# Experts' first product with the weights held in TensorE and the rows streaming

## The chip, the cores and the metric

The kernel runs on one core of a Trainium2 chip. The metric is the device time of one execution in microseconds, the median of the runs shown. All data are float32.

## The reference

Three blocks follow each other. The change is in the third, a mixture of experts on x (2304 tokens of 512):

```
for b in range(B):
    prev_e = -1
    for s in range(S):
        fresh_e = int(np.argmax(logits[b, s]))
        e = fresh_e if s == 0 or local_gate[b, s] < 0.5 else (prev_e if prev_e >= 0 else fresh_e)
        prev_e = e
        p = softmax(logits[b, s])
        h = np.maximum(x[b, s] @ w1[e], 0.0)      # w1: 8 experts of 512 x 1024
        out[b, s] = p[e] * (h @ w2[e])            # w2: 8 experts of 1024 x 512
```

Before it come an attention with only the 32 largest scores of each row kept, and a gated feed-forward block (keys, squares, values, a sigmoid) on its output. Neither is touched.

## The kernel before, in words

One program per engine, each written out in order, with semaphores between them. Attention and the second block are interleaved by a schedule that is worked out when the kernel is built; they end at about 810 us. Then VectorE and TensorE build routing tables (the tokens sorted by expert, in tiles of 128 tokens of one expert each; up to 25 tiles, of which those past the last used one are skipped at run time), and the last stage computes the tiles.

The last stage is a program of 25 tiles: five written out (t = 0 to 4), then a loop over i = 1 to 4 whose body holds five more, u = 0 to 4, each under a test `used > t`. Per tile:

- GpSimd gathers 128 rows into XG[:, u] with an indirect DMA (L619), five tiles ahead, and scatters the results Y[:, u] with another (L626). Five row buffers, one for each u.
- TensorE turns the rows with four transposes into PTR2 (L1205, `x_transposes`), a tile ahead except at u = 0; ScalarE evicts them to XGT (L779).
- TensorE computes H = x @ w1 in two halves of 512 columns, `hidden(h)` at L1220: the row block XGT[:, c, :] is the stationary operand, 512 columns of weights stream; four chunks of the contraction add up in bank PS[:, h].
- ScalarE (half 0, L788) and VectorE (half 1, L973) evict with ReLU to HX. TensorE turns HX in four transposes a half (`turn(h)`, L1230) into PTR; ScalarE (L790) and VectorE (L975) evict to HT.
- TensorE computes Y = H @ w2, `output` at L1236: HT[:, f, :] stationary, 512 columns of weights streaming, eight chunks into one bank. ScalarE scales and evicts it to Y (L796).

Weights lie in BIG, three slots of an expert each. SyncE loads them (L471, L473) once an expert three back is done, and announces each with w_ready; TensorE waits for w_ready at the tile's start (L1244). The slot and the expert of a tile come from the table ROWI by register loads (L1209, L1210), so weights in BIG have addresses that only registers hold. The order on TensorE is written out by hand at L1244 to L1262: the second half's product is split around the first half's turn, and the output product around the second's, so that evictions are covered.

X1T and XM are buffers of the second block and not in use in the last stage. The second block's products (L1102, L1099) hold weights stationary and stream up to 192 rows.

Of the kernel before, what the change touches and what calls it, by code (L numbers as in the profile page):

```python
# [13 lines left out]
DM = H * D  # L14
FF = 1024
E = 8
# [4 lines left out]
DC = DM // 128  # L21
FC = FF // 128
# [208 lines left out]
TILE = 128  # L231
ETILES = NT // TILE + E - 1
WSLOTS = 3
UNROLL = 5
# [22 lines left out]
def build(nc, q, k, v, mu_k, mu_r, w_k, w_v, w_r, w_gate, w_local, w1, w2, consts, out):  # L257
# [8 lines left out]
    with ctx:  # L266
# [6 lines left out]
        def sem(name):  # L273
            return ctx.enter_context(nc.semaphore(name))
# [92 lines left out]

        XG = MIXBUF[:, 0:UNROLL * DM].rearrange("p (u d) -> p u d", u=UNROLL)
        Y = MIXBUF[:, UNROLL * DM:2 * UNROLL * DM].rearrange("p (u d) -> p u d", u=UNROLL)
        HX = MIXBUF[:, 2 * UNROLL * DM:2 * UNROLL * DM + FF].rearrange("p (h f) -> p h f", h=2)  # L370
        HT = MIXBUF[:, 2 * UNROLL * DM + FF:2 * UNROLL * DM + 2 * FF].rearrange("p (f x) -> p f x", f=FC)
        XGT = MIXBUF[:, 2 * UNROLL * DM + 2 * FF:2 * UNROLL * DM + 2 * FF + DM].rearrange("p (c x) -> p c x", c=DC)
        RT = sb("RT", [128, UNROLL, 2], i32)


# [13 lines left out]
        gathered = [sem(f"gathered{u}") for u in range(UNROLL)]  # L389
        scattered = [sem(f"scattered{u}") for u in range(UNROLL)]  # L390
        rt_done, xt_done, xgt_ready, h_done = sem("rt_done"), sem("xt_done"), sem("xgt_ready"), sem("h_done")
        hx_act, hx_dve, ht_done, ht_act, ht_dve = sem("hx_act"), sem("hx_dve"), sem("ht_done"), sem("ht_act"), sem("ht_dve")
        tile_done, y_done = sem("tile_done"), sem("y_done")
        held = {n: sem(f"held_{n}") for n in ("pe", "dve", "pool")}
        row_stored = [sem(f"row_stored{i}") for i in range(2)]
# [1 line left out]
        def wait(eng, s, value):  # L397

            if not isinstance(value, int) or value > 0:
                eng.wait_ge(s, value)  # L400
# [241 lines left out]
        def _(act):  # L642
# [126 lines left out]


            act.wait_ge(route, ROUTE["tables"])
            act.sem_inc(hx_act, 1)
            act.sem_inc(y_done, 2)

            def xgt(t):
# [5 lines left out]
            def expert_tile(t, i, u):  # L781
                if u == 0:
                    xgt(t)
                def compute():

                    wait(act, h_done, 2 * t + 1)
                    wait(act, ht_done, 2 * t - 1)
                    nc.scalar.activation(HX[:, 0, :], PS[:, 0, :], ACT.Relu).then_inc(hx_act, 1)  # L788
                    wait(act, ht_done, 2 * t + 1)
                    nc.scalar.activation(HT[:, 0:FC // 2, :], PTR[:, 0, :].rearrange("p (f x) -> p f x", x=TILE), ACT.Copy).then_inc(ht_act, 1)  # L790
                    if u < UNROLL - 1:
                        xgt(t + 1)

                    wait(act, tile_done, t + 2)
                    wait(act, scattered[u], 16 * i)
                    nc.scalar.activation(Y[:, u, :], PY[u % 3][:, :], ACT.Copy, scale=RT[:, u, 1:2].bitcast(f32)).then_inc(y_done, 1)  # L796

                if isinstance(t, int):
                    compute()
                    return  # L800
                with act.If(used > t):
                    compute()
                with act.Else():

                    wait(act, y_done, t + 2)
                    wait(act, xgt_ready, t + 1)
                    act.sem_inc(hx_act, 1)
                    act.sem_inc(ht_act, 1)
                    if u < UNROLL - 1:
                        act.sem_inc(xgt_ready, 1)  # L810
                    act.sem_inc(y_done, 1)
# [9 lines left out]
        def _(dve):  # L821
# [142 lines left out]
            link(nc.vector.tensor_copy(TAB[:, :, 1].bitcast(f32), PTR2[:, ETILES:2 * ETILES]), "list")  # L964


            dve.sem_inc(hx_dve, 1)

            def expert_tile(t):
                def compute():  # L970
                    wait(dve, h_done, 2 * t + 2)
                    wait(dve, ht_done, 2 * t)
                    nc.vector.tensor_scalar(HX[:, 1, :], PS[:, 1, :], 0.0, None, ALU.max).then_inc(hx_dve, 1)  # L973
                    wait(dve, ht_done, 2 * t + 2)
                    nc.vector.tensor_copy(HT[:, FC // 2:FC, :], PTR[:, 1, :].rearrange("p (f x) -> p f x", x=TILE)).then_inc(ht_dve, 1)  # L975

                if isinstance(t, int):
                    compute()
                    return
                with dve.If(used > t):  # L980
                    compute()
                with dve.Else():

                    wait(dve, ht_dve, t)
                    dve.sem_inc(hx_dve, 1)
                    dve.sem_inc(ht_dve, 1)

            for u in range(UNROLL):
# [7 lines left out]
        def _(pe):  # L996
# [209 lines left out]
                last.then_inc(xt_done, 1)  # L1206

            def expert_tile(t, i, u):
                expert = pe.value_load(ROWI[0:1, bass.ds(t, 1)], min_val=0, max_val=E - 1)  # L1209
                slot = pe.value_load(ROWI[0:1, bass.ds(t + ETILES, 1)], min_val=0, max_val=WSLOTS - 1)  # L1210

                def weight(at, n):
                    return BIG[:, bass.ds(slot * WEXP + at, n)]

                def hidden(h, chunks):

                    if chunks[0] == 0:
                        wait(pe, (hx_act, hx_dve)[h], t + 1)
                    for c in chunks:
                        last = nc.tensor.matmul(PS[:, h, :], XGT[:, c, :], weight(c * FF + h * 512, 512),  # L1220
                                                start=(c == 0), stop=(c == DC - 1))
                    if chunks[-1] == DC - 1:
                        last.then_inc(h_done, 1)

                def turn(h):

                    wait(pe, (hx_act, hx_dve)[h], t + 2)
                    wait(pe, (ht_act, ht_dve)[h], t)
                    for f in range(FC // 2):
                        last = nc.tensor.transpose(PTR[:, h, f * 128:(f + 1) * 128], HX[:, h, f * 128:(f + 1) * 128], ident)  # L1230
                    last.then_inc(ht_done, 1)

                def output(fs):

# [6 lines left out]
                    x_transposes(t, i, u)  # L1241

                def compute():
                    wait(pe, w_ready, expert + 1)  # L1244
                    wait(pe, xgt_ready, t + 1)
                    hidden(0, [0, 1, 2, 3])
                    hidden(1, [0, 1])

                    turn(0)
                    hidden(1, [2, 3])  # L1250
                    if u < UNROLL - 1:
                        x_transposes(t + 1, i, u + 1)
                    wait(pe, ht_act, t + 1)
                    wait(pe, y_done, t + 1)
                    output([0, 1])

                    turn(1)
                    output([2, 3])
                    wait(pe, ht_dve, t + 1)
                    last = output([4, 5, 6, 7])  # L1260
                    last.then_inc(tile_done, 1)
# [7 lines left out]
                with pe.Else():  # L1269

                    wait(pe, y_done, t + 2)
                    if u < UNROLL - 1:
                        pe.sem_inc(xt_done, 1)
                    pe.sem_inc(h_done, 2)
                    pe.sem_inc(ht_done, 2)
                    pe.sem_inc(tile_done, 1)

            for u in range(UNROLL):
# [52 lines left out]
```

## Time and profile before

| | us |
|---|---|
| median of 3 runs | 1203.28 (1203.15 to 1204.09) |
| profiled execution, its own time | 1202.12 |
| span of its profile, first to last instruction | 1200.3 |
| TensorE busy | 1112.6 (93%) |
| VectorE busy | 758.3 (63%) |
| ScalarE busy | 553.0 (46%) |
| GpSimd busy | 436.7 (36%) |
| mean granted clock of TensorE | 0.959 |

The busy shares are averages over stages with different limits: VectorE's work is nearly all in the attention. Of a product in float32 the profile shows two records, each with its weight load on a line of its own (PEld). A record's duration goes on while the next has begun, so the pace is read from the starts of a row of records and not from their mean duration. "[1.00 <-ACT WMIX L779]" behind a row of the timeline is the idle time ahead of it and what ended it. Names are those of the tensor that holds a view: HX, HT, XG, XGT and Y are in WMIX, PS, PTR and PTR2 in SIX, all weights of the experts in BIG.

### The profile page before, as it was taken

What the parts mean: (1) busy time and instruction counts of PE and PEld (TensorE: products, weight loads), DVE (VectorE), ACT (ScalarE), POOL (GpSimd) and SP (SyncE); (2) the same over time, 40 slices, a digit from 0 to 9 for tenths busy, and PEclk for the clock granted to TensorE, in tenths of its full rate; (3) what the DMA queues carried; (4) which work ended last, traced back from release to release, by engine and by line L of the source; (5) the groups of instructions that cost most, each with busy time, mean ns of one, the idle gap of its engine ahead of it and who ended that gap; (6) DMA issues with size and microseconds to landing.
All of it is one profiled execution on the core that took longest, in us unless ns stands there. A gap on an engine that the chain in (4) does not pass through costs nothing.

```text
span 1200.3 us, 23810 instructions
## 1 busy us (share of the span) xinstructions
PE 1112.6 (93%) x9036; PEld 863.2 (72%) x9037; DVE 758.3 (63%) x1624; ACT 553.0 (46%) x921; POOL 436.7 (36%) x561
## 2 busy tenths in 40 slices
PE   5999999899999999999999999975799999999996
PEld 4888898788888888888898899973444444444442
DVE  6999999999999989999999795005100000000000
ACT  3656766766666666666676466220111111111111
POOL 1235555555454455455555356220211111111111
PEclk9899999999999899999999799985899999999998
DMA  6810100200010200000000000009241714411010
GB/s 139 255 37 10 36 8 13 69 19 18 20 28 13 65 5 21 15 8 8 15 1 2 14 2 8 16 24 398 61 168 48 290 35 175 173 35 35 34 35 4
DMA packets 81744, 70.96 MB, mean 59 GB/s; under 512 B 61991, under 2 KB 61991, under 8 KB 81642
## 3 DMA queue, kind: packets, MB, share of 16 engines
q1 hardware_dynamic: 77586, 58.26, 15.5%
q0 software_dynamic: 4000, 11.28, 2.8%
q8 instruction: 69, 1.13, 0.4%
q14 instruction: 33, 0.27, 0.1%
q10 hardware_dynamic: 56, 0.02, 0.0%
HBM read 60.08 MB, written 11.27 MB: 59 GB/s over the span
## 4 chain that ended last, share of the span: by engine, by line
PE 79%; DVE 5%; ACT 5%; SPq 4%; issue 4%; POOL 1%; DMA 1%; ACTq 0%; POOLq 0%; DVEq 0%
PE PM L1102 16%; PE SIX L1220 13%; PE PM L1236 10%; PE PM L1099 10%; PE SIX L1054 7%; PE SIX L1040 5%; PE SIX L1025 5%; PE PM L1132 5%; PE SIX L1236 2%; DVE TOP L842 2%; DVE BIG L851 2%; PE SIX L1230 2%; SPq L432 1%; PE PM L1117 1%; SPq L431 1%
## 5 line engine op out<-in xcount | busy, mean ns | idle before, releaser
L842 DVE MAX8 TOP<-BIG 128x8 f32<-128x576 f32 x576 | 405.5, 744 | 21.0 <-ACT BIG L660 20.8
L851 DVE MATCH_REPLACE8 BIG<-TOP,BIG 128x576 f32<-128x576 f32 x432 | 316.7, 739 | 0.0
L515 POOL TENSOR_TENSOR P<-BIG,P 128x576 f32<-128x576 f32 x144 | 202.8, 1432 | 83.8 <-ACT P L649 83.4
L1102 PE MATMUL PM<-XM,WMIX 128*128 128x128 f32 (+3 forms) x1632 | 217.5, 290 | 8.0 <-POOL XM L550 4.2
L1102 PEld LDWEIGHTS PM<-XM,WMIX 128*128 128x128 f32 x1632 | 204.7, 195 | 11.4 <-issue 4.3
L973 DVE TENSOR_SCALAR WMIX<-SIX 128x512 f32<-128x512 f32 x22 | 15.2, 691 | 270.5 <-PE SIX L1220 270.5
L1220 PE MATMUL SIX<-BIG,WMIX 128*128 x352 | 160.3, 598 | 5.5 <-ACT WMIX L779 4.7
L1099 PE MATMUL PM<-KSQ,WMIX 128*128 128x128 f32 (+3 forms) x1088 | 143.8, 288 | 0.1
L1099 PEld LDWEIGHTS PM<-KSQ,WMIX 128*128 128x128 f32 x1088 | 136.2, 194 | 1.4 <-ACT XROW L726 0.2
L1236 PE MATMUL PM<-BIG,WMIX 128*128 x288 | 129.5, 592 | 0.0
L1220 PEld LDWEIGHTS SIX<-BIG,WMIX 128*128 128x128 f32 x352 | 65.4, 192 | 78.9 <-issue 78.9
L660 ACT ACTIVATE BIG<-SIX 128x1152 f32<-128x1152 f32 x72 | 81.5, 1132 | 83.1 <-PE SIX L1025 74.8
L649 ACT ACTIVATE P<-BIG,NB 128x576 f32<-128x576 f32 x144 | 103.1, 766 | 11.1 <-DVE NB L828 11.1
L654 ACT ACTIVATE P<-P,NB 128x576 f32<-128x576 f32 x144 | 105.6, 770 | 0.0
L626 POOL DMA_INDIRECT out<-WMIX,RT x25 | 25.3, 1012 | 219.9 <-ACT WMIX L796 204.9
L1054 PE MATMUL SIX<-BIG 128*64 128x65 f32 x2880 | 102.8, 227 | 0.0
L1054 PEld LDWEIGHTS SIX<-BIG 128*64 128x64 f32 x2880 | 92.6, 140 | 9.9 <-issue 3.7
L550 POOL TENSOR_TENSOR XM<-MT,XT 128x128 f32<-128x128 f32 (+3 forms) x136 | 56.8, 449 | 95.2 <-ACT MT L686 95.2
L1236 PEld LDWEIGHTS PM<-BIG,WMIX 128*128 128x128 f32 x288 | 52.2, 190 | 53.6 <-issue 53.6
L1132 PE MATMUL PM<-C 128*128 128x128 f32 x554 | 78.0, 296 | 12.7 <-ACT BIG L694 8.6
L1025 PE MATMUL SIX<-BIG 64*128 64x64 f32 (+1 forms) x512 | 87.8, 457 | 0.8 <-ACT BIG L697 0.8
L666 ACT ACTIVATE BIG<-SIX 128x1152 f32<-128x1152 f32 x72 | 81.4, 1130 | 6.4 <-PE SIX L1041 6.4
(127 smaller groups left out, 1052.1 us busy)
## 6 DMA issues: line engine op xcount, KB each, us to landing
BIG<-in_moe_w SPq DMA_DIRECT2D x16, 2048.0 KB, 13.2
x_rows<-XROW SPq DMA_DIRECT2D x24, 192.0 KB, 2.0
BIG<-in_k SPq DMA_DIRECT2D x32, 128.0 KB, 2.4
BIG<-in_q SPq DMA_DIRECT2D x32, 128.0 KB, 2.5
BIG<-in_v SPq DMA_DIRECT2D x32, 128.0 KB, 2.4
WMIX<-in_moe_w_k SPq DMA_DIRECT2D x1, 2048.0 KB, 8.5
WMIX<-in_moe_w_v SPq DMA_DIRECT2D x1, 2048.0 KB, 15.3
WMIX<-in_moe_w_r SPq DMA_DIRECT2D x1, 1024.0 KB, 10.6
```

The source lines that it names most:

```text
L515: nc.gpsimd.tensor_tensor(P[n % 2][:, t, :], SC[n % 3][:, t, :], P[n % 2][:, t, :], ALU.subtract).then_inc(sub_done, 1)
L649: nc.scalar.activation(P[n % 2][:, t, :], SC[n % 3][:, t, :], ACT.Relu, bias=NB[:, n % 2, t, 1:2], scale=-HUGE).then_inc(relu_done, 1)
L654: nc.scalar.activation(P[n % 2][:, t, :], P[n % 2][:, t, :], ACT.Exp, bias=NB[:, n % 2, t, 0:1]).then_inc(exp_done, 1)
L842: nc.vector.max(TOP[:, n % 2, t, 8 * r:8 * r + 8], src[:, t, :]).then_inc(top, 1)
L851: nc.vector.match_replace(WK[:, t, :], TOP[:, n % 2, t, 8 * r:8 * r + 8], src[:, t, :], NEG).then_inc(top, 1)
L1025: last = nc.tensor.matmul(o, qt[:, 128 * c:128 * (c + 1)], kt, start=True, stop=True)
L1054: last = nc.tensor.matmul(PO[rows, t, :], PT[:, FULL * t + x if x < FULL else 2 * FULL, rows], V[b % 2][:, head_of(n, t, half), x, :], sta ...
L1099: last = nc.tensor.matmul(o, wv[:, c, f * 128:(f + 1) * 128], KSQ[:, c, 0:n], start=(c == 0), stop=(c == FC - 1))
L1102: last = nc.tensor.matmul(o, (wk if kind == "k" else wr)[:, c, f * 128:(f + 1) * 128], XM[:, at % 2, "kr".index(kind), c, 0:n], start=(c = ...
L1132: nc.tensor.matmul(PM[(j + 1) % 2][:, 0:128], ident, C[:, 0:128], start=True, stop=True)
L1220: last = nc.tensor.matmul(PS[:, h, :], XGT[:, c, :], weight(c * FF + h * 512, 512), start=(c == 0), stop=(c == DC - 1))
L1236: last = nc.tensor.matmul(PY[u % 3][:, :], HT[:, f, :], weight(DC * FF + f * DM, DM), start=(f == 0), stop=(f == FC - 1))
```

## The change

The first product's operands change places: 128x128 blocks of w1 are stationary and the 128 rows of XGT stream, so each block of the result is already H turned, 128 of F by 128 rows. It lands in PS[:, h] as four blocks of 128 columns; ScalarE and VectorE evict with ReLU straight to HT. HX, the transposes `turn(h)` and the semaphores hx_act, hx_dve and ht_done go. VectorE copies each half of a tile's w1 (four chunks of 512) from its slot in BIG to a fixed place, W1S[0] in X1T and W1S[1] in XM, one tile ahead, after its own eviction; it reads the expert and the slot by register loads and waits for w_ready, TensorE waits for w1_copied. TensorE no longer reads the expert. The order on TensorE is now: `hidden(0)`, `hidden(1)`, the next tile's row transposes, `output` without a break.

```diff
--- before.py
+++ after.py
@@ -367,9 +367,10 @@
 
         XG = MIXBUF[:, 0:UNROLL * DM].rearrange("p (u d) -> p u d", u=UNROLL)
         Y = MIXBUF[:, UNROLL * DM:2 * UNROLL * DM].rearrange("p (u d) -> p u d", u=UNROLL)
-        HX = MIXBUF[:, 2 * UNROLL * DM:2 * UNROLL * DM + FF].rearrange("p (h f) -> p h f", h=2)
-        HT = MIXBUF[:, 2 * UNROLL * DM + FF:2 * UNROLL * DM + 2 * FF].rearrange("p (f x) -> p f x", f=FC)
-        XGT = MIXBUF[:, 2 * UNROLL * DM + 2 * FF:2 * UNROLL * DM + 2 * FF + DM].rearrange("p (c x) -> p c x", c=DC)
+        HT = MIXBUF[:, 2 * UNROLL * DM:2 * UNROLL * DM + FF].rearrange("p (f x) -> p f x", f=FC)
+        XGT = MIXBUF[:, 2 * UNROLL * DM + FF:2 * UNROLL * DM + FF + DM].rearrange("p (c x) -> p c x", c=DC)
+        W1S = [t[:, 0:DC * 512].rearrange("p (c f) -> p c f", c=DC)
+               for t in (X1T.rearrange("p c s -> p (c s)"), XM.rearrange("p n w c s -> p (n w c s)"))]
         RT = sb("RT", [128, UNROLL, 2], i32)
 
 
@@ -389,7 +390,7 @@
         gathered = [sem(f"gathered{u}") for u in range(UNROLL)]
         scattered = [sem(f"scattered{u}") for u in range(UNROLL)]
         rt_done, xt_done, xgt_ready, h_done = sem("rt_done"), sem("xt_done"), sem("xgt_ready"), sem("h_done")
-        hx_act, hx_dve, ht_done, ht_act, ht_dve = sem("hx_act"), sem("hx_dve"), sem("ht_done"), sem("ht_act"), sem("ht_dve")
+        w1_copied, ht_act, ht_dve = sem("w1_copied"), sem("ht_act"), sem("ht_dve")
         tile_done, y_done = sem("tile_done"), sem("y_done")
         held = {n: sem(f"held_{n}") for n in ("pe", "dve", "pool")}
         row_stored = [sem(f"row_stored{i}") for i in range(2)]
@@ -769,7 +770,6 @@
 
 
             act.wait_ge(route, ROUTE["tables"])
-            act.sem_inc(hx_act, 1)
             act.sem_inc(y_done, 2)
 
             def xgt(t):
@@ -784,10 +784,7 @@
                 def compute():
 
                     wait(act, h_done, 2 * t + 1)
-                    wait(act, ht_done, 2 * t - 1)
-                    nc.scalar.activation(HX[:, 0, :], PS[:, 0, :], ACT.Relu).then_inc(hx_act, 1)
-                    wait(act, ht_done, 2 * t + 1)
-                    nc.scalar.activation(HT[:, 0:FC // 2, :], PTR[:, 0, :].rearrange("p (f x) -> p f x", x=TILE), ACT.Copy).then_inc(ht_act, 1)
+                    nc.scalar.activation(HT[:, 0:FC // 2, :], PS[:, 0, :].rearrange("p (f x) -> p f x", x=TILE), ACT.Relu).then_inc(ht_act, 1)
                     if u < UNROLL - 1:
                         xgt(t + 1)
 
@@ -804,7 +801,6 @@
 
                     wait(act, y_done, t + 2)
                     wait(act, xgt_ready, t + 1)
-                    act.sem_inc(hx_act, 1)
                     act.sem_inc(ht_act, 1)
                     if u < UNROLL - 1:
                         act.sem_inc(xgt_ready, 1)
@@ -964,15 +960,23 @@
             link(nc.vector.tensor_copy(TAB[:, :, 1].bitcast(f32), PTR2[:, ETILES:2 * ETILES]), "list")
 
 
-            dve.sem_inc(hx_dve, 1)
+            def copy_w1(t):
+
+                expert = dve.value_load(ROWI[0:1, bass.ds(t, 1)], min_val=0, max_val=E - 1)
+                slot = dve.value_load(ROWI[0:1, bass.ds(t + ETILES, 1)], min_val=0, max_val=WSLOTS - 1)
+                first = BIG[:, bass.ds(slot * WEXP, DC * FF)].rearrange("p (c f) -> p c f", c=DC)
+                wait(dve, w_ready, expert + 1)
+                for h in range(2):
+                    nc.vector.tensor_copy(W1S[h], first[:, :, h * 512:(h + 1) * 512]).then_inc(w1_copied, 1)
+
+            copy_w1(0)
 
             def expert_tile(t):
                 def compute():
                     wait(dve, h_done, 2 * t + 2)
-                    wait(dve, ht_done, 2 * t)
-                    nc.vector.tensor_scalar(HX[:, 1, :], PS[:, 1, :], 0.0, None, ALU.max).then_inc(hx_dve, 1)
-                    wait(dve, ht_done, 2 * t + 2)
-                    nc.vector.tensor_copy(HT[:, FC // 2:FC, :], PTR[:, 1, :].rearrange("p (f x) -> p f x", x=TILE)).then_inc(ht_dve, 1)
+                    nc.vector.tensor_scalar(HT[:, FC // 2:FC, :], PS[:, 1, :].rearrange("p (f x) -> p f x", x=TILE), 0.0, None,
+                                            ALU.max).then_inc(ht_dve, 1)
+                    copy_w1(t + 1)
 
                 if isinstance(t, int):
                     compute()
@@ -982,7 +986,6 @@
                 with dve.Else():
 
                     wait(dve, ht_dve, t)
-                    dve.sem_inc(hx_dve, 1)
                     dve.sem_inc(ht_dve, 1)
 
             for u in range(UNROLL):
@@ -1206,29 +1209,20 @@
                 last.then_inc(xt_done, 1)
 
             def expert_tile(t, i, u):
-                expert = pe.value_load(ROWI[0:1, bass.ds(t, 1)], min_val=0, max_val=E - 1)
                 slot = pe.value_load(ROWI[0:1, bass.ds(t + ETILES, 1)], min_val=0, max_val=WSLOTS - 1)
 
                 def weight(at, n):
                     return BIG[:, bass.ds(slot * WEXP + at, n)]
 
-                def hidden(h, chunks):
-
-                    if chunks[0] == 0:
-                        wait(pe, (hx_act, hx_dve)[h], t + 1)
-                    for c in chunks:
-                        last = nc.tensor.matmul(PS[:, h, :], XGT[:, c, :], weight(c * FF + h * 512, 512),
-                                                start=(c == 0), stop=(c == DC - 1))
-                    if chunks[-1] == DC - 1:
-                        last.then_inc(h_done, 1)
-
-                def turn(h):
-
-                    wait(pe, (hx_act, hx_dve)[h], t + 2)
+                def hidden(h):
+
+                    wait(pe, w1_copied, 2 * t + h + 1)
                     wait(pe, (ht_act, ht_dve)[h], t)
                     for f in range(FC // 2):
-                        last = nc.tensor.transpose(PTR[:, h, f * 128:(f + 1) * 128], HX[:, h, f * 128:(f + 1) * 128], ident)
-                    last.then_inc(ht_done, 1)
+                        for c in range(DC):
+                            last = nc.tensor.matmul(PS[:, h, f * TILE:(f + 1) * TILE], W1S[h][:, c, f * 128:(f + 1) * 128], XGT[:, c, :],
+                                                    start=(c == 0), stop=(c == DC - 1))
+                    last.then_inc(h_done, 1)
 
                 def output(fs):
 
@@ -1241,21 +1235,14 @@
                     x_transposes(t, i, u)
 
                 def compute():
-                    wait(pe, w_ready, expert + 1)
                     wait(pe, xgt_ready, t + 1)
-                    hidden(0, [0, 1, 2, 3])
-                    hidden(1, [0, 1])
-
-                    turn(0)
-                    hidden(1, [2, 3])
+                    hidden(0)
+                    hidden(1)
                     if u < UNROLL - 1:
                         x_transposes(t + 1, i, u + 1)
                     wait(pe, ht_act, t + 1)
                     wait(pe, y_done, t + 1)
-                    output([0, 1])
-
-                    turn(1)
-                    output([2, 3])
+                    output([0, 1, 2, 3])
                     wait(pe, ht_dve, t + 1)
                     last = output([4, 5, 6, 7])
                     last.then_inc(tile_done, 1)
@@ -1272,7 +1259,6 @@
                     if u < UNROLL - 1:
                         pe.sem_inc(xt_done, 1)
                     pe.sem_inc(h_done, 2)
-                    pe.sem_inc(ht_done, 2)
                     pe.sem_inc(tile_done, 1)
 
             for u in range(UNROLL):
```

## Rows read from the trace of the kernel before

**Rows 1.** Stretches: us, then busy us (records) of PE, PEld, DVE, ACT, POOL; PEclk, DMA share, GB/s.

```profile
800.00:850.00 50.00, 27.30 (x170) 20.65 (x168) 20.75 (x48) 2.42 (x7) 4.90 (x8) 0.66 0.72 269
850.80:926.00 75.20, 75.20 (x214) 36.12 (x215) 6.92 (x10) 11.11 (x18) 10.90 (x15) 0.98 0.26 92
927.00:1001.00 74.00, 72.32 (x214) 34.87 (x213) 6.92 (x10) 12.39 (x20) 10.97 (x15) 1.00 0.40 144
```

**Rows 2.** Who waited for whom, 900 to 1200 us: total us, times, longest.

```profile
DVE WMIX L973 <- PE SIX L1220: 231.0, 19, 14.1
...
PE SIX L1220 <- ACT WMIX L779: 4.7, 4, 1.7
```

**Rows 3.** Timeline at a group's start (u = 0): start us, us, engine, line, records.

```profile
1004.65 0.69 ACT L796 ACTIVATE WMIX<-PM,RT 128x512 f32<-128x512 f32 x1 [8.51 <-PE PM L1236]
...
1005.24 0.59 ACT L779 ACTIVATE WMIX<-SIX 128x512 f32<-128x512 f32 x1
...
1005.97 5.41 PE L1220 MATMUL SIX<-BIG,WMIX 128*128 x12 [1.00 <-ACT WMIX L779]
```

**Rows 4.** Timeline of TensorE over one tile's period.

```profile
1015.53 0.60 PE L1230 MATMUL SIX<-C,WMIX 128*128 128x128 f32 x4
1015.96 5.32 PE L1236 MATMUL PM<-BIG,WMIX 128*128 x12
...
1030.58 0.60 PE L1230 MATMUL SIX<-C,WMIX 128*128 128x128 f32 x4
```

**Rows 5.** Groups by form, 930 to 1200 us: busy us, mean ns of one, idle before.

```profile
L1236 PE MATMUL PM<-BIG,WMIX 128*128 x224 | 100.8, 592 | 0.0
...
L1230 PE MATMUL SIX<-C,WMIX 128*128 128x128 f32 x136 | 20.4, 273 | 0.0
...
L788 ACT ACTIVATE WMIX<-SIX 128x512 f32<-128x512 f32 x17 | 10.1, 597 | 51.5 <-PE SIX L1220 51.5
```

**Rows 6.** The page: costliest groups, and a DMA issue with us to landing.

```profile
L1102 PEld LDWEIGHTS PM<-XM,WMIX 128*128 128x128 f32 x1632 | 204.7, 195 | 11.4 <-issue 4.3
L973 DVE TENSOR_SCALAR WMIX<-SIX 128x512 f32<-128x512 f32 x22 | 15.2, 691 | 270.5 <-PE SIX L1220 270.5
...
x_rows<-XROW SPq DMA_DIRECT2D x24, 192.0 KB, 2.0
```

**Rows 7.** Timeline of TensorE in the second block's stage.

```profile
526.91 3.74 PE L1102 MATMUL PM<-XM,WMIX 128*128 128x128 f32 x32
530.58 1.39 PE L1054 MATMUL SIX<-BIG 128*64 128x65 f32 x40
```

**Rows 8.** Timeline where the last stage starts.

```profile
837.97 5.49 PE L1194 MATMUL SIX<-WMIX 96*128 96x50 f32 x48
...
845.15 1.21 POOL L619 DMA_INDIRECT WMIX<-x_rows,RT  x1 [0.93 <-POOL RT L615]
...
848.82 1.11 PE L1205 MATMUL SIX<-C,WMIX 128*128 128x128 f32 x4 [5.36 <-DMA WMIX<-x_rows,RT]
...
850.77 6.90 PE L1220 MATMUL SIX<-BIG,WMIX 128*128 x12 [0.84 <-issue]
```

**Rows 9.** Groups by form of VectorE, 795 to 860 us, operands in SBUF.

```profile
L951 DVE TENSOR_TENSOR WMIX<-PLC,C 96x768 f32<-96x768 f32 x4 | 3.8, 955 | 0.1
...
L911 DVE SCALAR_TENSOR_TENSOR WMIX<-WMIX 4x576 f32<-4x576 f32 x1 | 0.7, 747 | 0.0
L910 DVE TENSOR_SCALAR WMIX<-WMIX 4x576 f32<-4x576 f32 x1 | 0.4, 448 | 0.0
```

**Rows 10.** Line L471, the load of w1 of an expert, eight issues.

```profile
DMA to landing us min/median/max: 7.9/8.6/20.9
```

**Rows 11.** DMA queues (packets, MB, share), 850 to 1003 us; then all of 1003 to 1200.

```profile
q8 instruction: 5, 0.08, 0.2%
...
q1 hardware_dynamic: 3136, 8.39, 11.7%
q0 software_dynamic: 2160, 5.81, 8.7%
```

## The prediction

> **What bounds the kernel now.** I cut the span into stretches first. The change touches only the last stage, the experts' tiles, so the question is what sets the pace there. In the stretches that follow the first product TensorE is busy for 75.2 of 75.2 us, then 72.3 of 74, at a granted clock of 0.98 and 1.00 (1.00 is the upper level, 2.4 GHz). VectorE works 7 us of each, ScalarE 11 to 12, GpSimd 11, and the DMA engines 26 to 40% [rows 1]. The chain of waits says the same from the other side: VectorE waits 231 us for the first product, while TensorE waits only 4.7 us in all, four times, for ScalarE's XGT eviction L779 [rows 2]. Those are the starts of a group of five tiles, where the eviction of Y (0.69) and that of XGT (0.59) stand in a row between the transposes and the first product [rows 3]. So in this stage a microsecond off TensorE's stream is a microsecond off the run, and one off any other engine is worth nothing.
>
> Second, TensorE's stream within a tile, from the timeline [rows 4]. A float32 product shows as two records. Twelve 512-column records take 5.32 us, the last of them 0.59 [rows 4, 5], so they start (5.32-0.59)/11 = 0.430 us apart; four transposes take 0.60, the last 0.27: 0.109 us apart. One period, from 1015.53 to 1030.58, is 15.05 us. 32 x 0.430 + 12 x 0.109 = 13.76 + 1.31 = 15.07: nothing else is in it, no wait, no branch, no register load. 22 tiles run (L973 stands 22 times, [rows 6]).
>
> **The change, part by part.** (1) The first product changes sides. Removed per tile: 16 records of 512 columns, 16 x 0.430 = 6.88 us. Added: 8 blocks of F by 4 chunks by 2 records = 64 records of 128 columns, each with 128x128 weights. The kernel has such records already, with the same shapes and the same four-step accumulation into slices of a bank: L1102. There 32 take 3.74 us, the last some 0.27, so (3.74-0.27)/31 = 0.112 us apart [rows 7]; L1194, whose moving rows are only 50 columns, keeps (5.49-0.27)/47 = 0.111 [rows 8]. Fewer columns do not make it faster, so at this size the weight load sets the pace and the 128 streamed columns run under it. 64 x 0.112 = 7.17 us, 0.29 more per tile than now. The bounds are 0.109 (the transposes: 6.98 us) and 0.1147, the L1102 group measured from its start to that of the next work, (530.58-526.91)/32 [rows 7] (7.34 us). I take 0.112, from the row that is the same instruction.
>
> (2) The eight transposes of H go: 8 x 0.109 = 0.87 us per tile. Net -0.87 + 0.29 = **-0.58 us per tile, -12.8 us for 22**. By the bounds of (1): -0.77 to -0.41, so -16.9 to -9.0 us.
>
> Here the Trainium skill speaks against the change. Its page "TensorE: Matmul & The Clock Gate", section "The mechanism", has weight loads overlap running matmuls only where the row groups differ; all of these use all 128 rows. By that rule each record would pay load and stream one after the other, which is rival C below; the L1102 rows disagree with it.
>
> (3) ScalarE loses one activation of 0.60 [rows 5] and keeps one, which now writes HT; VectorE loses its second eviction, as long as the first (0.69, [rows 6]). Both hid beside TensorE: worth nothing. Nothing becomes late either. Half 0 is due at `output`, one eviction after `hidden(0)`, and `hidden(1)` (32 x 0.112 = 3.6 us) covers it. Half 1 has four row transposes and 8 output records (0.44 + 3.44 = 3.9 us) above its 0.69 us. Banks come free as before: `hidden(h)` of the next tile needs an eviction that was done several us earlier.
>
> (4) VectorE copies 2 x 2048 float32 per partition for the next tile, queued behind its own eviction. No row has this copy. From above: the two-input operations in SBUF, 576 elements in 0.747 and 768 in 0.955, add 1.08 ns an element, so 2048 take 0.955 + 1280 x 1.08 ns = 2.34 us. From below: the one-input operation on 576 took 0.448 against 0.747 [rows 9]; at half the slope 2048 take 0.448 + 1472 x 0.54 ns = 1.24 us. The copy has one input, so I take 1.24. TensorE asks for half 0 of the next tile 4 x 0.109 + 16 x 0.430 = 7.3 us after `hidden(1)` ends. The chain is a signal (some 0.2), the eviction 0.69, two register loads, and 1.24, at most 2.34: without the register loads 2.1 to 3.2, so at the worst 4.1 us are left for those. Half 1 is due another 3.6 us later. Cost: nothing, hidden by the eight output products; without that cover each us would cost 22. The wait for the weights moves from TensorE to VectorE and comes about 7 us earlier; behind it stand only this copy and the next eviction. A first half of weights lands at most 20.9 us after issue [rows 10] and TensorE never waited for one [rows 2]; loads are issued when an expert three back is done, two experts ahead of use. Nothing.
>
> (5) The stage's start. Once the tables stand, VectorE now runs two register loads and copies 2 x 1.24 us while GpSimd prepares the first gather (845.15), for which TensorE waits until 848.82; the first product is at 850.77, so the copies themselves are in time [rows 8]. But this gather is on the path (later ones are not: there are five row buffers). If the copies hold GpSimd up, at most both copies' 2.5 us are lost, once; the least is 0. No row has the two together; I take 1.0. In a sentence that the sum does not need: "SBUF — State Buffer" of the Trainium skill, section "SBUF: two separate sides", says that GpSimd cannot write descriptors while VectorE runs a two-port copy, which would put this term at its upper end. Part of the first tile runs at half clock (0.66 in the stretch before, 0.98 in the next, [rows 1]); the idle time ahead of it stays, so I leave that alone.
>
> (6) The tail does not change: last eviction, five scatters, their landing. The spare copy for the tile after the last falls under its output products.
>
> **Sum.** -12.8 + 1.0 = -11.8 us. The profiled execution had 1202.12 us (span 1200.3), 1.16 below the median of 1203.28; it should become 1190.3 (span 1188.5), and the median 1203.28 - 11.8 = **1191.5 us**. Bounds of the terms: 1203.28 - 16.9 = 1186.4 and 1203.28 - 9.0 + 2.5 = 1196.8.
>
> **Rivals.** A, a smaller gain, from instruction fetch. Loads and matmuls per tile go from 88 to 168, so the loop body of five tiles from 440 to 840 besides register work. Instruction packets come until 1003 us and none after [rows 11]: the old body was kept, and its jumps back cost nothing. That a body nearly twice as long is kept no row shows. If it isn't, each of the three jumps waits for a fetch; the nearest row is the landing of a 192 KB store, 2.0 us [rows 6], and from above the first gather's 3.7 us (845.15 to 848.82, [rows 8]): 6 to 11 us back, 1197.5 to 1202.5. For it: only the size. Against: the stage before is straight code of these short records and runs without gaps. 12%.
>
> B, no difference. Break-even is (6.88 + 0.87)/64 = 0.121 us a record, 9 ns above L1102's. Here 64 follow each other and then meet dynamic addresses and waits; 0.119 to 0.123 gives 1201 to 1206. But L1102 ran beside four busy engines and held 0.112, hence 7%.
>
> C, slower: the weight loads come out from under the matmuls. The place is `hidden`, the price 0.109 + 0.112 = 0.221 us a record, 64 x 0.221 = 14.1 us in place of 7.75: +6.4 us a tile, +141, about 1345. It decides from 0.121 us on. For it: loads show as 0.195 us each, longer than the 0.112 between them [rows 6]. Against: L1102 and L1194, where they overlap [rows 7, 8]. 5%; the skill's rule stands for it too.
>
> D, the copy becomes the bound. It decides when signal, eviction, register loads and half 0's copy pass 7.3 us; the gain is gone 0.6 us later, and at 1.2 us past it the time is 1217. VectorE would have 5 x 3.2 = 16 us of work in a group of tiles, in place of 7 [rows 1]. 4%.
>
> **Chances.** Main case 72% (1186.4 to 1196.8), A 12%, B 7%, C 5%, D 4%. The range takes the main case and the nearer part of A: 1188.0 to 1198.5; what lies below 1188 needs the transposes' spacing, which neither matmul row shows. About 0.2% (2.4 us) can be told from no change: faster 0.84 (main, A), same 0.07 (B), slower 0.09 (C, D).
>
> **What would show it.** The 32 records of a `hidden` should last some 3.74 us, a period 14.5 us, and TensorE's only wait in the stage stay that of about 1 us at the start of each five tiles. Copies should last 1.24 us and never be what TensorE waited for; the first gather lands up to 2.5 us later. It is wrong if the short records are over 0.115 us apart, if gaps stand at the jumps back with instruction packets in the later iterations, or if TensorE waits for X1T or XM, the copies' places.

## The result, and the profile after

| | before | after |
|---|---|---|
| median, us | 1203.22 (1203.14 to 1204.09, 4 runs) | 1187.93 (1186.12 to 1188.69, 4 runs) |
| ratio, 95% interval | | 0.9871 [0.984, 0.9902] |
| profiled execution, its own time, us | 1202.12 | 1187.39 |
| span, us | 1200.3 | 1185.5 |
| from the table's last operation to the end of the span, us | 356.5 | 345.2 |
| ahead of that, us | 843.8 | 840.3 |

Forecast were 1191.5, with a range from 1188.0 to 1198.5 and a change of -11.8. The median fell 15.3 us and stands 0.07 us under the range. Of the 14.8 us between the two profiled spans, the last two lines of the table say where they went: the stage that was changed became 11.3 us shorter, and another 3.5 us went ahead of it, where both programs do the same work.

In the changed kernel the first product is L1223, the row transposes L1208, `output` L1230, the copies L970, VectorE's eviction L977. The timeline of its TensorE over one tile's period, which answers to [rows 4]:

```profile
1012.58 3.73 PE L1223 MATMUL SIX<-WMIX,X1T 128*128 128x128 f32 x32
1016.15 3.74 PE L1223 MATMUL SIX<-WMIX,XM 128*128 128x128 f32 x32
1019.72 0.60 PE L1208 MATMUL SIX<-C,WMIX 128*128 128x128 f32 x4
1020.16 7.03 PE L1230 MATMUL PM<-BIG,WMIX 128*128 x16
1027.03 3.18 PE L1223 MATMUL SIX<-WMIX,X1T 128*128 128x128 f32 x27
```

The period, 1012.58 to 1027.03, is 14.45 us against 15.05 of [rows 4]. A half of the first product runs 3.74 us; its last record takes some 0.27 of them, so the records start (3.74-0.27)/31 = 0.112 us apart, as those of L1102 did in [rows 7]. Each piece starts where the one before it ends but for the overlap of the last record: no gap between the halves, none before the transposes, none at the change of tile.

The groups by form, 840 to 1190 us:

```profile
L1223 PE MATMUL SIX<-WMIX,X1T 128*128 128x128 f32 x704 | 85.0, 280 | 5.8 <-ACT WMIX L779 5.8
...
L970 DVE COPY X1T<-BIG 128x2048 f32 x23 | 28.2, 1228 | 22.7 <-issue 22.7
...
L970 DVE COPY XM<-BIG 128x2048 f32 x23 | 28.1, 1220 | 0.0
```

704 = 22 tiles x 32. TensorE's idle time ahead of the first product, 5.8 us, is 0.69 ahead of the very first product and 5.1 at the four group starts, 4.7 in [rows 2]. A copy takes 1.22 us, close to the lower of the two prices. The 22.7 us of "issue" in 23 places, some 1 us a tile, stand where VectorE does its register loads. The waits name no copy as what TensorE waited for:

```profile
DVE WMIX L977 <- PE SIX L1223: 238.7, 22, 13.1
...
DVE X1T L970 <- issue: 22.7, 23, 1.8
...
PE SIX L1223 <- ACT WMIX L779: 5.8, 5, 1.5
```

The start of the stage, which answers to [rows 8], from the timeline:

```profile
840.28 0.18 DVE L960 COPY TAB<-SIX 128x25 f32<-128x25 f32 x1
840.53 0.18 POOL L616 COPY RT<-TAB 128x2 int32<-128x2 int32 x1 [38.28 <-DVE TAB L960]
841.63 1.99 POOL L620 DMA_INDIRECT WMIX<-x_rows,RT  x1 [0.91 <-POOL RT L616]
842.27 1.23 DVE L970 COPY X1T<-BIG 128x2048 f32 x1 [1.80 <-issue]
843.41 1.23 DVE L970 COPY XM<-BIG 128x2048 f32 x1
843.63 1.04 POOL L616 COPY RT<-TAB 128x2 int32<-128x2 int32 x1
...
846.05 1.12 PE L1208 MATMUL SIX<-C,WMIX 128*128 128x128 f32 x4 [6.09 <-DMA WMIX<-x_rows,RT]
...
847.85 6.32 PE L1223 MATMUL SIX<-WMIX,X1T 128*128 128x128 f32 x32 [0.69 <-ACT WMIX L779]
```

The first gather's issue takes 1.99 us and not 1.21; it ends 0.12 us behind the copy into X1T, and GpSimd's next small copy, 0.18 us otherwise, takes 1.04 beside the copy into XM. From the start of the gather to the transposes 4.42 us pass, before 3.67: +0.75 us on the path. And the first half of the product takes 6.32 us, where it takes 3.73 later on: the granted clock from 847.85 to 853.50 us was 0.54, so most of it ran at half clock. The stretches of 18 us around the start say how long that lasted (before, then after; the column behind POOL is the granted clock):

```profile
840.00:858.00 18.00, 11.80 (x52) 7.52 (x52) 2.35 (x10) 1.19 (x2) 6.04 (x10) 0.72 0.34 106
```

```profile
836.00:854.00 18.00, 11.22 (x70) 10.66 (x70) 5.00 (x13) 0.60 (x1) 7.66 (x10) 0.62 0.38 116
```

At the lower level (1.2 GHz) the granted clock is 0.5, so the time spent there is (1-0.72) x 2 x 18 = 10 us before and (1-0.62) x 2 x 18 = 13.7 us after. It is one stretch in each profile, of 10.2 and 13.7 us.

The instruction packets, from the DMA queues: 847 to 1000 us, then all that 1000 to 1185 us holds. After the first turn of the loop no instruction packet came, as in [rows 11], and no gap stands at the jumps back but the wait for XGT: nothing was fetched for the longer body again either.

```profile
q8 instruction: 7, 0.11, 0.4%
```

```profile
q1 hardware_dynamic: 2977, 7.74, 11.2%
q0 software_dynamic: 2160, 5.81, 9.5%
```

### The profile page after: what moved, and what is told of

Same layout as the page of the kernel before. It is cut to its first block, busy times and chain, and to the rows that moved or that the text cites. A ratio compares the mean times of both kernels' runs of the same rounds, so it can differ in the third digit from the quotient of the medians.

```text
span 1185.5 us, 25480 instructions
## 1 busy us (share of the span) xinstructions
PE 1096.7 (93%) x9916; PEld 935.7 (79%) x9917; DVE 798.2 (67%) x1649; ACT 539.8 (46%) x899; POOL 441.6 (37%) x561
## 4 chain that ended last, share of the span: by engine, by line
PE 83%; ACT 5%; SPq 4%; issue 4%; POOL 1%; DMA 1%; DVE 1%; ACTq 0%; POOLq 0%; DVEq 0%
PE PM L1105 17%; PE SIX L1223 14%; PE PM L1102 11%; PE PM L1230 10%; PE SIX L1057 8%; PE SIX L1043 6%; PE SIX L1028 5%; PE PM L1135 5%; PE SIX L1230 2%; SPq L433 1%; PE PM L1120 1%; SPq L421 1%; ACT BIG L667 1%; SPq L432 1%; ACT P L650 1%
## 5 line engine op out<-in xcount | busy, mean ns | idle before, releaser
L977 DVE TENSOR_SCALAR WMIX<-SIX 128x512 f32<-128x512 f32 x22 | 15.2, 692 | 238.7 <-PE SIX L1223 238.7
L1102 PE MATMUL PM<-KSQ,WMIX 128*128 128x128 f32 (+3 forms) x1088 | 141.9, 286 | 0.1
L1102 PEld LDWEIGHTS PM<-KSQ,WMIX 128*128 128x128 f32 x1088 | 134.2, 191 | 1.4 <-ACT XROW L727 0.2
L1230 PE MATMUL PM<-BIG,WMIX 128*128 x288 | 126.6, 592 | 0.0
L661 ACT ACTIVATE BIG<-SIX 128x1152 f32<-128x1152 f32 x72 | 81.5, 1132 | 85.9 <-PE SIX L1028 77.6
L1230 PEld LDWEIGHTS PM<-BIG,WMIX 128*128 128x128 f32 x288 | 53.3, 190 | 60.3 <-issue 60.3
L1223 PEld LDWEIGHTS SIX<-WMIX,X1T 128*128 128x128 f32 x704 | 84.1, 197 | 15.2 <-issue 14.1
L1223 PE MATMUL SIX<-WMIX,X1T 128*128 128x128 f32 x704 | 85.0, 280 | 5.8 <-ACT WMIX L779 5.8
L1135 PEld LDWEIGHTS PM<-C 128*128 128x128 f32 x554 | 71.9, 208 | 17.2 <-ACT BIG L695 10.8
```

The lines of the kernel that those rows point to most:

```text
L1102: last = nc.tensor.matmul(o, wv[:, c, f * 128:(f + 1) * 128], KSQ[:, c, 0:n], start=(c == 0), stop=(c == FC - 1))
L1135: nc.tensor.matmul(PM[(j + 1) % 2][:, 0:128], ident, C[:, 0:128], start=True, stop=True)
L1223: last = nc.tensor.matmul(PS[:, h, f * TILE:(f + 1) * TILE], W1S[h][:, c, f * 128:(f + 1) * 128], XGT[:, c, :], start=(c == 0), stop=(c == ...
L1230: last = nc.tensor.matmul(PY[u % 3][:, :], HT[:, f, :], weight(DC * FF + f * DM, DM), start=(f == 0), stop=(f == FC - 1))
```

## The experiments

A ratio compares runs that were taken side by side on one chip. Below, "the stage" is the time from the table's last operation (the copy to TAB) to the end of the span, read from each profile. "The tiles' stretch" of the expectations is counted from the start of the last record of the first row transposes to that of TensorE's last record: 339.2 us before, 327.2 after. How long the half clock lasted is read from each profile's record of the granted clock. e5, e6, e8 and e9 have one run each, and only their profiles are used.

### e1 and e2: the two kernels once more

No edit. They ask where the 3.5 us ahead of the stage come from.

> The kernel before, unchanged, profiled and timed again. Of the 14.8 us between the two profiled spans, 3.5 us lie ahead of the last stage, where the two programs are the same: VectorE's first routing operation (L891) starts at 809.0 us before and at 805.5 after. Theory 1 (chance of one execution: where the half-clock stretches fall ahead of the stage): L891 starts anywhere from 805 to 810 in this profile, and the times spread over 3 us or more. Theory 2 (fixed by the program): L891 again at 809.0 within 0.5 us, the median again at 1203.2 within 0.5 us.

> The changed kernel, unchanged, profiled and timed again. Theory 1 (chance): L891 (L887 in this file) starts anywhere from 805 to 810 us, median anywhere from 1186 to 1192. Theory 2 (fixed by the program): it starts at 805.5 within 0.5 us and the median stays at 1187.9 within 0.7 us. Either way the stage from the table's last operation to the end of the span takes 345.2 us, 11.3 less than before.

Measured: the kernel before 1200.8 us (1196.3 to 1208.2 in 12 runs; 1202.9 in 18 more that ran as reference), the changed one 1189.6 (1186.3 to 1195.4, 6 runs), ratio 0.9896 [0.9863, 0.9928]. VectorE's first routing operation of the same program moved from 809.0 to 803.5 us:

```profile
803.54 0.35 DVE L891 TENSOR_REDUCE MX<-LG 96x24 f32<-96x192 f32 x1 [41.97 <-ACT LG L730]
```

and that of the changed one from 805.5 to 813.0, 3.5 us ahead of the stage turning into 9.5 behind it:

```profile
813.01 0.35 DVE L887 TENSOR_REDUCE MX<-LG 96x24 f32<-96x192 f32 x1 [41.98 <-ACT LG L731]
```

What differs between the executions is the granted clock; the stretch 600 to 700 us of e1 and then of e2:

```profile
600.00:700.00 100.00, 96.85 (x1005) 88.46 (x1004) 98.37 (x214) 64.26 (x111) 51.49 (x71) 0.98 0.02 5
```

```profile
600.00:700.00 100.00, 96.84 (x924) 88.27 (x921) 92.55 (x200) 60.42 (x101) 47.88 (x66) 0.91 0.02 5
```

0.98 is 4 us at half clock in these 100, 0.91 is 18; 1005 records were done in the one and 924 in the other. Over all the time ahead of the stage the granted clock was at half for 78.5 and 71.7 us in the first two profiles, and for 64.9 and 85.3 us in e1 and e2. Half of the differences is 3.4 and 10.2 us, and the stage began 3.5 us earlier and 10.2 us later. The runs' own clocks say it for whole executions: of e1's twelve those of 1196.3 to 1197.8 us had 0.964 or 0.965, those of 1203.2 to 1205.1 had 0.957 to 0.960, that of 1208.2 had 0.954. The stage took 356.6 and 345.5 us (356.5 and 345.2 in the first two profiles). So theory 1 holds: the time ahead of the stage is drawn anew in each execution, over some 10 us, and the stage repeats within 0.3 us here. What decides when the clock falls in one execution and not in another no run shows. Why the four runs of each kernel in the first comparison lay so close together no run shows.

### e3: short records alone

```diff
-                    for c in chunks:
-                        last = nc.tensor.matmul(PS[:, h, :], XGT[:, c, :], weight(c * FF + h * 512, 512),
-                                                start=(c == 0), stop=(c == DC - 1))
...
+                    for p in pieces:
+                        for c in range(DC):
+                            last = nc.tensor.matmul(PS[:, h, p * 128:(p + 1) * 128], XGT[:, c, :], weight(c * FF + h * 512 + p * 128, 128),
+                                                    start=(c == 0), stop=(c == DC - 1))
```

(on the kernel before; the argument `chunks` becomes `pieces`)

> The kernel before with each 512-column product of its first product cut into four of 128 columns (rows still stationary, loaded anew for each piece; weights still stream from register-held addresses; transposes kept). It has the 64 short records per tile of the changed kernel and nothing else of it. Theory: 64 x 0.112 = 7.17 us in place of 6.88 per tile, +0.29 x 22 = +6.4 us, so about 1209.6. Rival B of the prediction (the short records run at 0.121 us in this stage): +0.87 x 22 = +19 us, about 1222. Rival C (weight loads exposed, 0.221 us): +160 us.

Measured: 1212.4 us (5 runs), ratio 1.0080 [1.0044, 1.0117], that is +5 to +14 us; the stage 363.4 us, the tiles' stretch 346.1, +6.9, where +6.4 was expected. Some 1 us of the +6.9 is half clock at the start, 13.7 us of it and not 10.2 (e8 below, with 10.2 us and 21 tiles in short records, has 344.9: +5.7, or 0.27 us a tile). The timeline of TensorE:

```profile
1019.48 1.95 PE L1221 MATMUL SIX<-BIG,WMIX 128*128 x16
1021.27 0.60 PE L1205 MATMUL SIX<-C,WMIX 128*128 128x128 f32 x4
```

16 records in 1.95 us are (1.95-0.27)/15 = 0.112 us apart, here with register-held addresses for the stream. The price of the short records is the forecast one, and rivals B and C (19 and 160 us) fall. The rest of the change, between two profiles with 13.7 us of half clock each, is then the transposes: 346.1 - 327.2 = 18.9 us, forecast 22 x 0.87 = 19.1.

### e4: no copies after the first tile

```diff
                                                             ALU.max).then_inc(ht_dve, 1)
-                    copy_w1(t + 1)
...
-                    wait(pe, w1_copied, 2 * t + h + 1)
+                    wait(pe, w1_copied, h + 1)
```

(on the changed kernel, with TensorE waiting for w_ready as before; later tiles are computed with the first tile's w1)

> The changed kernel with VectorE copying only the first tile's w1; all later tiles use that copy, so the first product of every expert but the first is computed with the wrong weights (that part of the computation is left out); TensorE waits for w_ready itself as before. Theory: the 44 later copies are hidden, so the time is that of the changed kernel within 0.5 us and a tile's period stays 14.5 us. Rival D: if copies cost TensorE anything (gathers held up, waits), the time falls by 1 us or more.

Measured: 1188.8 us, ratio 0.9880 [0.9839, 0.9922]; stage 345.0 (345.2 to 345.5 with the copies), tiles' stretch 326.8 (327.2 and 327.4). The period is unchanged, from the timeline of TensorE 14.45 us:

```profile
1012.59 0.60 PE L1207 MATMUL SIX<-C,WMIX 128*128 128x128 f32 x4
...
1027.04 0.60 PE L1207 MATMUL SIX<-C,WMIX 128*128 128x128 f32 x4
```

The 44 later copies cost TensorE 0.4 to 0.6 us together, less than the 1 us that the rival wanted. Their cover holds.

### e5 and e6: how much cover there is

```diff
                 for h in range(2):
+                    for n in range(2):
+                        wait(dve, again, 4 * t + 2 * h + n)
+                        nc.vector.tensor_copy(idle, idle).then_inc(again, 1)
                     nc.vector.tensor_copy(W1S[h], first[:, :, h * 512:(h + 1) * 512]).then_inc(w1_copied, 1)
```

(e5, on the changed kernel; `idle` is KSQ as one row of 1536; e6 has 5 in place of 2 and waits for 10 * t + 5 * h + n)

> The changed kernel with two idle copies on VectorE (1536 float32 of KSQ onto itself) ahead of each of its two copies of w1. Theory (hidden, 7.3 us of cover for half 0 and 10.9 for half 1): each idle copy takes some 0.95 us, so half 0 is ready 0.2 + 0.69 + 0.94 + 1.9 + 1.2 = 4.9 us after hidden(1) ends and half 1 at 8.1; the tiles' stretch of TensorE, from its first product to its last record, stays 327.3 us within 0.5. Rival (the copies already stand close to the bound, or VectorE's work costs TensorE anything by itself): the stretch grows by 1 us or more.

> The same with five idle copies ahead of each copy of w1. Theory: half 0 ready at 0.2 + 0.69 + 0.94 + 4.75 + 1.2 = 7.8 us, half 1 at 13.7 us after hidden(1) ends, where 10.9 is the cover: TensorE now waits for the copy of half 1, a period of about 13.7 + 3.6 = 17.3 us in place of 14.5, so about +2.9 x 21 = +60 us on the tiles' stretch (387), and the waits name VectorE's L970. Rival: another cover exists (TensorE's queue, say), and the stretch grows by less than 20 us.

Measured, e5: stage 343.8 us, tiles' stretch 326.1, no longer than without the extra work (it is 1.1 us shorter, and only 10.2 us of half clock fell on its start). Its timeline:

```profile
1010.56 0.69 DVE L983 TENSOR_SCALAR WMIX<-SIX 128x512 f32<-128x512 f32 x1 [8.24 <-PE SIX L1229]
1012.19 1.95 DVE L975 COPY KSQ<-KSQ 128x1536 f32<-128x1536 f32 x2 [0.94 <-issue]
1014.06 1.22 DVE L976 COPY X1T<-BIG 128x2048 f32 x1
1015.19 1.95 DVE L975 COPY KSQ<-KSQ 128x1536 f32<-128x1536 f32 x2
1017.05 1.22 DVE L976 COPY XM<-BIG 128x2048 f32 x1
1017.66 3.73 PE L1229 MATMUL SIX<-WMIX,X1T 128*128 128x128 f32 x32
```

The first copy is there at 1015.28, 4.9 us after hidden(1) ended (0.2 ahead of 1010.56), and TensorE takes it at 1017.66; the second, at 1018.27, is needed at 1021.24. e6: 1260.2 us, stage 418.0, tiles' stretch 398.2, +71 where +60 was expected, and the waits now name the copy:

```profile
PE SIX L1229 <- DVE XM L976: 41.8, 21, 2.2
```

In the timeline of e6's TensorE:

```profile
1045.37 3.84 PE L1229 MATMUL SIX<-WMIX,X1T 128*128 128x128 f32 x32 [0.50 <-DVE X1T L976]
1051.36 5.46 PE L1229 MATMUL SIX<-WMIX,XM 128*128 128x128 f32 x32 [2.15 <-DVE XM L976]
1056.66 0.60 PE L1214 MATMUL SIX<-C,WMIX 128*128 128x128 f32 x4
```

Both halves are waited for, half 0 as forecast by half a us. The second half of this tile's product takes 5.46 us and not 3.84. It ran partly at half clock, in one of six stretches of 3.4 us which the stage has here behind its start, and not once in the kernel without these waits. They are 6 x 1.7 = 10 us of the 71. So rival D was a real bound, but not only at the decision point that was given, half 0 at 7.3 us: where both copies take longer, half 1 passes its 10.9 us first, and it made the longer wait (2.15 us against 0.50). As they are, the copies stay clear of both: half 0 by 7.3 - (0.2 + 0.69 + 0.98 + 1.22) = 4.2 us, half 1 by 10.9 - 4.3 = 6.6.

### e7 and e8: the clock at the stage's start

```diff
             pe.wait_ge(route, ROUTE["tables"])
+            fill(3)
```

(e7, on the changed kernel; e8 is e3 with `hidden` as before at t = 0)

> The changed kernel with three idle 512-column products on TensorE while it waits for the first gather. In the profiles so far the half-clock stretch at the stage's start lasts 10.2 us in both kernels with 512-column first products and 13.7 us in all four with 128-column ones. Theory 1 (the clock follows TensorE's work, and the idle 5.5 us before the first transposes keep it low): the half-clock stretch ends before the first product, which then takes 3.7 us for its first half instead of 6.3, and all of the tiles' stretch shrinks by 3 us (324.3). Theory 2 (it depends on what the first tile's records are): the half-clock stretch still reaches 5 us or more into the first product.

> The kernel of e3 (kernel before with its first product in 128-column pieces) but with the first tile's product left in 512 columns. Theory 2 of e7 (the short records of the first tile keep the clock low for 3.4 us longer): the half-clock stretch at the stage's start is 10.2 us again. Theory 1, or chance: 13.7 us as in e3. The tiles' stretch is about 346.1 - 0.3 - up to 1.7 = 344.1 to 345.8 us.

Measured, e7: 1188.1 us, ratio 0.9877 [0.9839, 0.9915]; stage 343.8 us. The 18 us around the start have a clock of 0.81, so 6.8 us at half clock and not 13.7, in two pieces; one of them still meets the first product:

```profile
853.45 5.22 PE L1224 MATMUL SIX<-WMIX,X1T 128*128 128x128 f32 x32 [0.69 <-ACT WMIX L779]
```

5.22 us in place of 6.32, and 1.5 us off the stage: half of what theory 1 expected. Even that can't be put down to the idle products, since e5, which has none, also shows 5.22 us there and a stage of 343.8. e8 had 10.2 us of half clock, as theory 2 wanted (stage 362.3 us, stretch 344.9; e3 had 363.4 and 346.1). But e5 and e9 (below) have 128-column records from the first tile on and show 10.2 us as well. Theory 2 as stated falls; whether the records shift the odds stays open: 13.7 us in eight of the ten profiles with short records in the first tile (e7 left out), in none of the three with long ones.

### e9 to e12: the start without the copies, the group starts, and the reference

e9 lets ScalarE copy the first tile's w1:

```diff
...
+            for half in range(2):
+                nc.scalar.activation(W1S[half], BIG[:, bass.ds(slot * WEXP, DC * FF)].rearrange("p (c f) -> p c f", c=DC)[:, :, half * 512:(half + 1) * 512],
+                                     ACT.Copy).then_inc(w1_copied, 1)
...
-            copy_w1(0)
```

e10 turns and evicts the rows of a group's first tile a tile ahead, too (ScalarE's `xgt` likewise; GpSimd issues one gather more):

```diff
-                    if u < UNROLL - 1:
-                        x_transposes(t + 1, i, u + 1)
+                    x_transposes(t + 1, i + (u + 1) // UNROLL, (u + 1) % UNROLL)
```

> The changed kernel with the first tile's two copies of w1 made by ScalarE, which is idle there, and not by VectorE. Theory (the copies held up GpSimd's first gather): from the table's last operation to the first row transposes pass 5.0 us as before, not 5.8, the first gather lasts 1.2 us and not 1.99, and the stage is 0.75 us shorter for it. Rival (the gather's own time varies): the first gather stays at 1.9 to 2.0 us.

> The changed kernel with the row transposes and the XGT eviction of each group's first tile moved a tile ahead, as inside a group (one extra gather feeds a 26th tile that never comes). Theory: the 1.24 us that TensorE waits for XGT at each of four group starts go, with some 0.3 us of first-record delay, so the tiles' stretch falls from 327.3 to about 321.5 and the time by 5 to 6 us against the changed kernel. Rival (the eviction of Y or the wait for the gather takes the place of that wait): the stretch falls by less than 2 us.

> e9 and e10 together. Theory: 6 to 7 us less than the changed kernel: the stage, from the table's last operation to the end of the span, falls from 345.3 to about 339, where the kernel before has 356.6. Rival: the two gains don't add, and it stays above 341.

> The changed kernel once more, beside e9 to e11 on one chip. Theory: its stage takes 345.3 us within 0.3 (343.7 where the half-clock stretch at the stage's start is 10.2 us), and its times spread over 10 us with how long half clock lasts ahead of the stage; the median lies 11 to 13 us under the kernel before. Rival (there is an extra gain ahead of the stage that the change brings): the median lies 14 us or more under it.

Measured, e9 (timeline of its start):

```profile
848.88 1.21 POOL L620 DMA_INDIRECT WMIX<-x_rows,RT  x1 [0.91 <-POOL RT L616]
849.16 1.89 ACT L779 ACTIVATE XM<-BIG 128x2048 f32 x1
850.11 0.20 POOL L616 COPY RT<-TAB 128x2 int32<-128x2 int32 x1
...
852.62 1.11 PE L1213 MATMUL SIX<-C,WMIX 128*128 128x128 f32 x4 [5.42 <-DMA WMIX<-x_rows,RT]
```

The gather takes 1.21 us again and the transposes follow it after 3.74 us: VectorE's copies, and not copies as such, had held it up. e11 shows the same, 1.22 us; and in e5, where VectorE's first operation there is an idle copy of 0.95 us, the gather takes 1.62. The stage of e9 is 343.6 us; of the 1.6 us that it is shorter, 1.1 fall to half clock of 10.2 us in place of 13.7, as in e5, and the rest, 0.5, is near the gather's 0.75. e10: 1186.4 us, ratio 0.9880 [0.9822, 0.9938], stage 339.7, tiles' stretch 321.5 as forecast; TensorE's waits of 5.8 us are down to one:

```profile
PE SIX L1228 <- ACT WMIX L786: 0.7, 1, 0.7
```

e11, both: 1182.7 us (1177.1 to 1184.2, 6 runs), ratio 0.9828 [0.9782, 0.9874], stage 338.7. e12, the changed kernel beside them: 1190.4 us (1187.2 to 1194.6, 8 runs), ratio 0.9907 [0.987, 0.9944], stage 345.2 us; its interval holds -11.8 us (0.9902), and the rival's 14 us (0.9884) is inside it too. What speaks against that rival is where the stage began: at 837.3 to 847.9 us in the four profiles of the kernel before and its variants, and at 840.3 to 848.0, so not earlier, in the ten of the changed one and its variants. e11 beats both kernels, by 6.5 us of stage against the changed one and 17.8 against the one before.

## Why the prediction was right or wrong, point by point

**The median (Sum): missed.** The forecast took 1203.28 as the time from which the change is counted, on three runs that lay within 1 us. That was one draw of a quantity that moves by 12 us (1196.3 to 1208.2 in e1), and the range had no term for it: its bounds were those of the costs alone. The step that failed is the sum's last line, 1203.28 - 11.8, which took all time outside the stage as fixed; 3.5 us of the 14.8 between the two profiles came from there. For the same reason "about 0.2% (2.4 us) can be told from no change" is too fine: e1, the same kernel against itself, has an interval of 0.9971 to 1.0025. And the result fell under 1188 without the transposes' spacing, which the prediction had asked for there. What the change itself did was -11.3 us by the stage of the first two profiles and -11.1 by e1 against e2; the ratios 0.9871, 0.9896 and 0.9907 are 15.5, 12.5 and 11.2 us of 1203. That -11.3 stands so near to the forecast -11.8 is in part luck: the terms missed by -0.4 (the pace), -0.25 (the start) and +1.1 us (the clock, below), and these nearly cancel.

**The pace (1), (2): right.** -0.58 us a tile was forecast from rows of another stage, -0.60 came. From the second tile on, all halves of the first product, 32 records with a 128-row load each, took 3.73 to 3.81 us. The Trainium skill's sentence in "The mechanism" of "TensorE: Matmul & The Clock Gate", that weight loads overlap only where the row groups differ, did not hold here. The prediction named that sentence alone; the same section of the Trainium skill also has loads into the background weight buffer pulled ahead of running matmuls. That would fit the 0.112 us, but where a load went no trace shows.

**Evictions and copies (3), (4): right.** 1.22 us a copy, about 1 us for the register loads, cover of 7.3 us for half 0; e4 and e5 show that it holds and e6 where it ends. No wait of TensorE for weights appeared.

**The start (5): direction right, size nearly.** +1.0 forecast, +0.75 measured. What the Trainium skill says in "SBUF: two separate sides" of "SBUF — State Buffer", that GpSimd cannot write descriptors while VectorE runs a two-port copy, fits: 1.99 us against 1.21, ending 0.12 us behind the copy. The upper end of 2.5 us, where the prediction had it put this term, did not come: the gather was held by one copy only.

**"I leave that alone", on the clock of the first tile: missed.** The prediction put this term at nothing; there were 13.7 us of half clock in place of 10.2, and more of it fell on the product. The tiles' stretch was 327.2 us, and 326.1 and 326.3 in e5 and e9 where half clock lasted 10.2: some +1.1 us. The parts add up: 22 x -0.60 + 0.75 + 1.1 = -11.35, measured -11.3. Why it lasted 13.7 us stays open.

**The tail (6): right.** From TensorE's last record to the end of the span pass some 10.9 us in both profiles. Rivals A (no packets in the later turns, no gap), B, C and D did not come. D had only half 0's decision point; e6 shows that half 1's comes first where both copies grow.

## What to carry to other kernels

Price a product in either orientation from rows of the same kernel, per record, with the record's spacing and not its duration: here 128x128 weight loads in float32 hid under 128 streamed columns at 0.112 us a record, so turning the operands round cost 4% of the product (7.17 us for 6.88) and saved every transpose of its result. What feeds the fixed place has the product behind it as cover, here 7.3 us for the first half and 10.9 for both; look at its first use, where there is no cover, and at what it may hold up there. And where an execution is longer than some stages at full clock, judge a change of 1% by the stage in the profile, and put the spread of the rest into the range.

## What the hardware showed beyond that

Identical programs took from 1196.3 to 1208.2 us, in step with TensorE's mean granted clock (0.965 to 0.954). Waits of TensorE of about 0.5 and 2.2 us, tile after tile, went with six stretches at half clock in e6, in a stage that has none behind its start without them. That is one profile, and whether the waits brought them on was not tested; if so, idle time of TensorE costs more than itself. VectorE's float32 copy of 2048 elements, SBUF to SBUF, held up the issue of GpSimd's indirect DMA (1.99 us for 1.21), and ScalarE's copy of the same elements did not.
